# Three pads in a partition's memory put TensorE's operands at multiples of 256 bytes

## The edit

Three tensors that nothing reads or writes are allocated: 128 bytes per partition below the weights of the first product, 192 bytes below the buffers that hold the transposed reciprocals, and 224 bytes below the transposed probabilities. Everything that is allocated behind a pad moves up by its size. With the pads, every operand of TensorE starts at a multiple of 256 bytes, but for the small tensors of reciprocals. Tensors start at multiples of 32 bytes. Before, the operands stood at these distances past a multiple of 256: `win_hi`, `win_lo`, `wout_lo` and `id_f` 128 bytes; `xb_h`, `xb_l`, `qk_a`, `qk_b`, `prob`, `prob_t`, `wout_hi`, `t_hi`, `t_lo`, `gh` and `gl` 192 bytes; `pt`, `v_st` and `xt` 224 bytes.

```diff
@@ -271,6 +271,8 @@
         def both(name, shape, dt=F32):
             return top.enter_context(nc.sbuf_tensor(name, shape, dt))
 
+
+        both("below_w_in", [P, 32])
         win_hi = both("win_hi", [P, KC, DF], F32R)
         with ExitStack() as raw:
 
@@ -282,6 +284,7 @@
 
         id_f = both("id_f", [P, P])
         sum_late, rec_late = both("sum_late", [P, 9, PAIRS - EARLY]), both("rec_late", [P, 9, PAIRS - EARLY])
+        both("below_reciprocals", [P, 48])
         rt = [both("rt_early", [9 * EARLY, P]), both("rt_late", [9 * (PAIRS - EARLY), P])]
 
 
@@ -320,6 +323,7 @@
 
         sum_all = [sb1("sum_early", [P, 9, EARLY]), sum_late]
         rec_all = [sb1("rec_early", [P, 9, EARLY]), rec_late]
+        sb1("below_p", [P, 56])
         pt = sb1("pt", [P, 2, NT, S])
         v_st = sb1("v_st", [P, 2, NT, D])
         xt = sb1("xt", [P, 2, SIDE])
```

## The program it belongs to

```python
def _attn_ref(q, k, v):                 # (4, 8, 576, 64)
    q_rot, k_rot = (rotate(q), rotate(k))
    scores = scale * np.matmul(q_rot, k_rot.transpose(0, 1, 3, 2))
    scores = scores - np.max(scores, axis=-1, keepdims=True)
    attn = np.exp(scores)
    attn = attn / (np.sum(attn, axis=-1, keepdims=True) + 1e-09)
    return np.matmul(attn, v).astype(np.float32)

def _moe_ref(x, w_in, w_out):           # (2304, 512), (512, 2048), (2048, 512)
    h = x @ w_in
    sp = np.where(h > 20.0, h, np.log1p(np.exp(np.minimum(h, 20.0))))
    g = h * np.tanh(sp)
    return (g @ w_out).astype(np.float32)
```

## Baseline

| | before |
|---|---|
| median of three runs | 611.13 us |
| profiled execution, its time | 611.58 us |
| profiled execution, its span | 609.4 us |
| TensorE matmul busy | 602.1 us (99%), 6066 matmuls |
| TensorE weight load busy | 528.6 us (87%) |
| VectorE busy | 466.2 us (77%) |
| ScalarE busy | 402.1 us (66%) |
| GpSimd busy | 247.7 us (41%) |
| granted TensorE clock over the span | 1.00 (2.4 GHz) |

### Its profile

The page is one execution under the profiler, slowest core; times in us unless marked ns, Lnnn a source line. Parts: engine busy times, 40 slices in busy tenths (PEclk is TensorE's granted clock), DMA queues, the critical chain, the costliest instruction groups (busy, mean ns, idle before and its releaser), DMA issues.

```text
span 609.4 us, 15370 instructions
## 1 busy us (share of the span) xinstructions
PE 602.1 (99%) x6066; PEld 528.6 (87%) x6066; DVE 466.2 (77%) x804; ACT 402.1 (66%) x632; POOL 247.7 (41%) x242
## 2 busy tenths in 40 slices
PE   8999999999999999999999999999999999999997
PEld 5666666666666679999999999999999999999997
DVE  6878878878878888989758768678587686686785
ACT  5977878877878889756564654736547555646451
POOL 3998888998998456201302203105004022022000
PEclk9999999999999999999999999999999999999999
DMA  7587767767765740102102102111021021020000
GB/s 275 160 252 213 216 202 206 212 213 243 207 208 164 198 115 2 35 1 70 35 2 70 34 7 62 34 37 37 29 69 34 0 69 34 0 69 0 34 0 35
DMA packets 44960, 59.19 MB, mean 97 GB/s; under 512 B 4976, under 2 KB 32688, under 8 KB 44912
## 3 DMA queue, kind: packets, MB, share of 16 engines
q1 hardware_dynamic: 44912, 58.54, 32.5%
HBM read 42.60 MB, written 9.51 MB: 86 GB/s over the span
## 4 chain that ended last, share of the span: by engine, by line
PE 90%; DVE 4%; DMA 2%; ACT 2%; POOL 1%; issue 1%; ACTq 0%; SPq 0%; DVEq 0%; POOLq 0%
PE ps_s L801 14%; PE ps_s L727 12%; PE ps_h L881 10%; PE ps_h L882 10%; PE ps_h L883 10%; PE ps_y L895 9%; PE ps_y L894 9%; PE ps_y L896 9%; PE ps_t L769 7%; DMA start_t<-start_in 1%; PE ps_t L787 1%; DMA wout_raw<-qk_in 1%; DVE m_sb L1271 1%; DVE gl L1329 1%; DVE m_sb L1283 1%
## 5 line engine op out<-in xcount | busy, mean ns | idle before, releaser
L881 PE MATMUL ps_h<-xb_h,win_hi 128*128 128x256 f32 x576 | 159.4, 277 | 0.0
L883 PE MATMUL ps_h<-xb_h,win_lo 128*128 128x256 f32 x576 | 159.2, 276 | 0.0
L882 PE MATMUL ps_h<-xb_l,win_hi 128*128 128x256 f32 x576 | 159.2, 276 | 0.0
L651 POOL TENSOR_TENSOR x_raw<-x_raw,y_sb 128x256 f32<-128x256 f32 x36 | 35.5, 1015 | 227.3 <-DMA y_sb<-r_early 130.4
L1078 ACT ACTIVATE m_sb<-m_sb 128x1024 f32<-128x1024 f32 x35 | 37.1, 1061 | 137.4 <-DVE m_sb L1271 137.1
L1181 DVE TENSOR_SCALAR_CACHE_REDUCE minus_s<-ps_s 128x576 f32<-128x576 f32 x144 | 106.0, 753 | 26.3 <-PE ps_s L727 23.9
L881 PEld LDWEIGHTS ps_h<-xb_h,win_hi 128*128 128x128 f32 x576 | 108.2, 188 | 0.5 <-issue 0.4
L882 PEld LDWEIGHTS ps_h<-xb_l,win_hi 128*128 128x128 f32 x576 | 108.1, 188 | 0.0
L883 PEld LDWEIGHTS ps_h<-xb_h,win_lo 128*128 128x128 f32 x576 | 108.1, 188 | 0.0
L894 PE MATMUL ps_y<-wout_hi,gh 128*128 128x256 f32 x360 | 101.2, 281 | 0.7 <-DVE gl L1329 0.4
L895 PE MATMUL ps_y<-wout_lo,gh 128*128 128x256 f32 x360 | 101.3, 281 | 0.0
(11 more groups left out here) (107 smaller groups left out, 1270.5 us busy)
## 6 DMA issues: line engine op xcount, KB each, us to landing
raw_b<-qk_in SPq DMA_DIRECT2D x15, 576.0 KB, 4.5
start_t<-qk_in SPq DMA_DIRECT2D x14, 576.0 KB, 4.3
v_st<-v_in SPq DMA_DIRECT2D x32, 160.0 KB, 2.8
x_transposed<-xt SPq DMA_DIRECT2D x64, 72.0 KB, 2.5
x_raw<-x_transposed SPq DMA_DIRECT2D x9, 512.0 KB, 3.8
y_out<-y_sb SPq DMA_DIRECT2D x18, 256.0 KB, 2.1
qk_b<-qk_a SPq DMA_DIRECT2D x29, 144.0 KB, 2.4
win_raw<-w_in SPq DMA_DIRECT2D x16, 256.0 KB, 4.4
```

What stands on the lines that cost most here:

```text
L881: nc.tensor.matmul(o, wh, xb_h[:, k, :], start=(k == 0), stop=False)
L882: nc.tensor.matmul(o, wh, xb_l[:, k, :], start=False, stop=False)
L883: mm = nc.tensor.matmul(o, wl, xb_h[:, k, :], start=False, stop=(k == KC - 1))
```

## Expected

The prediction took TensorE to set the time nearly everywhere. Gains of 3.5 us in the second product and a few tenths in P times V made 611.1 - 3.9 = 607.2 us, between 598.5 and 612.3.

## On the chip

The edit cost 2.2% of the run time.

With the three pads the kernel takes 624.1 us (median of six runs, 623.7 to 624.45) against 611.1 us before. The ratio is 1.0216, with a 95% interval of 1.0203 to 1.0229: 13 us slower.

A forecast was written before the change was run, and what follows sets the result against it.

The forecast's parts named there:

- TensorE sets the time in the MLP: Nearly everywhere, TensorE busy 602.1 of 609.4 us; never idle from 300 to 400 us, 866 matmuls costing 115.5 ns each.
- the pads could only act through how TensorE takes its operands: Whole kernel: no instruction, byte or wait removed; VectorE, ScalarE and GpSimd have slack, so only TensorE's operand intake could change.
- half of the 4.5 ns between the two products: MLP: placement explains half the difference between 117.8 and 113.3 ns; about 1,570 second-product matmuls gain 3.5 us.
- The other candidate for the gap: MLP second product: changing PSUM region every three matmuls explains the 4.5 ns, which pads leave alone; no separate chance given.
- The gap in P times V: Attention: 258 ns per pair against 240 in the scores; placement gives a few tenths of a microsecond on 640 matmuls.
- The way to the slower side: Moving and stationary operands at the same 256-byte phase interfere: 1 ns on each of 3,294 matmuls, 614.4 us; slower 0.14.
- the case that all of the gaps were placement: MLP, both products: 3,294 matmuls times 8.7 ns give back 28 us, 583 us; held unlikely, no separate chance.

## Review

### Why the prediction was wrong

The main cause of the 13 us is the distance between where the moving and the stationary operand of a matmul start, taken modulo 256 bytes. With the clock and the instructions as they were, only addresses changed. Before the change the moving operand of the MLP's first product started 64 bytes above its weights; the pads put both at the same place, and in 1,488 of that product's 1,728 matmuls the interval went from 113.3 to 120.0 ns, 9.9 us. The second product, which stood at 0 in most of its matmuls already, lost 2.0 us more in the same stretch; together that is the 11.95 us by which the stretch grew. With the second pad alone, which puts all operands of the MLP 128 bytes past a multiple of 256 and none at one, the kernel took 624.22 us; with the first pad alone, which keeps the distances and puts the weights at multiples of 256, it took 611.3 us. What the five other layouts and the kernels before and after showed in the MLP's steady stretch (from the sixth chunk of the first product to the last 132 matmuls of the second), for matmuls of 256 columns with a weight load for each:

| start of moving less start of stationary, modulo 256 bytes | ns per matmul | seen in |
|---|---|---|
| 0 | 120.0 | both products with all pads; both with the second alone; summed weights before |
| 64 | 113.3 | first product before and with the first pad alone; second product with all pads and the gates (its stationary operands) 192 bytes higher |
| 128 | 118.5; 120.0 in one chunk of four | first product with the first pad and a second of 64 bytes |
| 192 (moving 64 below) | 117.9 | second product with all pads and the gates 64 bytes higher |
| 0, 192, 0 in turn | 117.7 | plain weights of the second product, before and with the first pad alone |
| 0, 128, 0 in turn | 117.9 | plain weights of the second product with the first pad and a second of 64 bytes |

The last two rows show that a matmul's own distance does not say all: from the rows for 0 and 192 one would estimate (2 x 120.0 + 117.9) / 3 = 119.3 ns for the mixture, and 117.7 was measured; for 0 and 128 it is 119.5 against 117.9.

- **That TensorE sets the time in the MLP, and that each nanosecond of a matmul's interval counts in full: right.** It is never idle from 300 to 400 us in either kernel, at a granted clock of 1.00, and TensorE's 12.8 us of added busy time are the 12.7 us of added span.
- **That the pads could only act through how TensorE takes its operands: right.** Busy times of VectorE and ScalarE stayed within 0.4 us, and GpSimd's fell by 3.4.
- **That aligned starts would give back half of the 4.5 ns between the two products, 3.5 us: wrong, and this is the step that failed.** The prediction took the distance of each operand from a multiple of 256 as the quantity, and read the first product's 113.3 ns as what a better, though not perfect, start gives. The traces of the runs show that the start as such does nothing: the first product took 113.3 ns with its weights at 128 and at 0, and 120.0 ns with everything at 128 and at 0. The first product was fast because its moving operand started 64 bytes above the stationary one: given the same distance, the second product ran at 113.3 ns as well. The change took that away.
- **The other candidate for the gap, that the second product changes its PSUM region every three matmuls: wrong.** With all three pads and only its gates (the stationary operands) moved by 192 bytes, the second product took 113.3 ns with those changes in place.
- **The gap in P times V, a few tenths of a microsecond: a wrong reading, and nothing came.** The prediction divided 2.58 us by ten pairs, 258 ns, and compared that with 240 ns between two pairs of the scores. The 2.58 us hold a first pair of 0.29 us and the end of the last one; the pairs between stand 243 ns apart, so there was next to no gap. The twenty matmuls take 2.58 us before and after, although `pt` and `v_st` moved from 224 to 0. They moved together, so the distances between them stayed as they were. Whether P times V would gain from another distance was not tried.
- **The way to the slower side was named, with a mechanism that fits the runs and a quarter of the loss.** The prediction wrote that operands at the same place in 256 bytes could get in each other's way, for 1 ns on each of 3,294 matmuls, 614.4 us, and gave slower 0.14. Measured, it is 6.7 ns on 1,488 matmuls and about 1.5 ns on 1,308. The layout before already held the evidence: with the summed weights, all operands stood at 192, and the trace showed 12 matmuls in 1.44 us there, 120.0 ns, beside 113.3 ns in the product whose operands stood apart. These rows, within the kernel at hand, pointed to the sign and the size. (The prediction's sum for the case that all of the gaps were placement, 3,294 times 8.7 ns, comes to 28.7 us and not 28; nothing hangs on it.)

The TensorE page of the Trainium skill (TensorE: Matmul & The Clock Gate, Back-to-back issue gap) says that in a stream of weight loads and matmuls both set the spacing, and gives N / 2.4 + 2.5 ns for a matmul by itself, with nothing in it for that load. By that formula 256 columns would take 109.2 ns, an estimate. The trace agrees that the load matters, as far as the runs go: no layout's steady chunks of the MLP came below 113.3 ns, and moving the stationary operands alone changed the second product from 120.0 to 113.3 ns.

The SBUF page of the Trainium skill (SBUF — State Buffer, Who interferes with whom) gives TensorE one read port for the moving operand and an independent one for weight loads. The runs differ from a picture in which the two reads never meet: in the MLP, the interval depended on their distance modulo 256 bytes. That the two reads compete for some part of the memory is the natural reading, but no run shows the place where they meet.

Two things stay open. The first is what besides the distance sets the interval. At the same distance of 64 bytes the same product ran at two rates. The first chunk of the MLP, 41 matmuls, in the kernel before and then with the first pad alone:

```profile
221.76 0.28 PE L882 MATMUL ps_h<-xb_l,win_hi 128*128 128x256 f32 x1
...
226.59 0.28 PE L881 MATMUL ps_h<-xb_h,win_hi 128*128 128x256 f32 x1
```
```profile
222.34 0.28 PE L884 MATMUL ps_h<-xb_l,win_hi 128*128 128x256 f32 x1
...
226.98 0.28 PE L883 MATMUL ps_h<-xb_h,win_hi 128*128 128x256 f32 x1
```

That is 4.83 / 41 = 117.8 ns and 4.64 / 41 = 113.2 ns. The second chunk in the kernel before, 47 matmuls, ran at 5.54 / 47 = 117.9 ns with addresses that later gave 113.3:

```profile
227.78 0.28 PE L882 MATMUL ps_h<-xb_l,win_hi 128*128 128x256 f32 x1
...
233.32 0.28 PE L881 MATMUL ps_h<-xb_h,win_hi 128*128 128x256 f32 x1
```

That is why the 13.8 us that one gets with 6.7 ns on all 1,728 matmuls of the first product (11.5 us) and 1.5 ns on all 1,566 of the second (2.3 us) came as 12.7 us. With all three pads and the gates 192 bytes higher, the steady stretch gave back what was expected of it, 335.52 - 326.80 = 8.7 us for 1,308 matmuls:

```profile
265.77:592.57 326.80, 326.80 (x2799) 326.80 (x2798) 243.01 (x314) 184.32 (x161) 53.60 (x56) 1.00 0.11 34
```

What is missing from the 10.5 us that 1,566 matmuls would give lies ahead of that stretch and behind it. Whether the two rates come from what TensorE did just before, from how the reads fall in time or from other engines was not taken apart. The second open thing is why a moving operand 64 bytes above is better than one 64 bytes below.

### What to carry to other kernels

Where matmuls follow each other without a gap and each has its own weight load, look at the interval from start to start and at where the stationary and the moving operand begin, modulo 256 bytes; what counted in the MLP here was their difference (moving operand 64 bytes above: 113.3 ns; none: 120.0 ns), and aligning everything to one round number made the worst case. Compare groups of matmuls of the same shape inside one trace whose operand pairs stand differently before changing anything. A pad or a new tensor ahead of the operands can move a kernel of this kind by 2% with no instruction changed.

### What the runs showed of the hardware that was not expected

- The interval of a 256-column float32r matmul with its weight load took values from 113.3 to 120.0 ns in its steady chunks, with only addresses changed, at a granted clock of 1.00. At 2.4 GHz the gap between the two is 16 columns of 0.417 ns; the best is 16 columns over the 106.7 ns of the 256.
- The period is 256 bytes, as far as the layouts tell: in the kernel with all pads and the gates 192 bytes higher, the high and the low sums of weights stand at different distances modulo 512 from the gates but the same modulo 256, and a chunk of 42 matmuls with both ran at 113.3 ns.
- One distance can have two rates: at 64 bytes, 41 matmuls of the first product took 117.8 ns each in the kernel before and 113.2 ns with the first pad alone.
- In attention, whose score matmuls work on 64 rows in pairs, a pair took 240 ns before and after, the time of 2 x 288 columns at 2.4 GHz, and a pair of P times V 243 ns. The transposes, sixteen in 0.50 and 0.51 us, showed no more than 0.01 us of difference where the distance went from 192 to 0.
